# Two blocks of an fp32 MLP computed side by side, in turns between two accumulator banks, with operands moved to multiples of 128 bytes

## What was changed

Two output blocks are computed together: for each block of the contraction, the two high-weight matmuls of one area, the two of the other, then the low-weight matmul of each. PE waits for two weight slots at a time (down2 keeps one slot for both areas). The rows of `w_out` in the stream are reordered for it, ScalarE's casts in down1 follow the new order, and up2 begins with two blocks of the contraction. Five small tiles are allocated after the large ones instead of in front of `inv_wide`, `o_t`, `xt_hi`, `xt_lo`, `w_hi`, `w_lo`.

```diff
--- before.py
+++ after.py
@@ -72,6 +72,7 @@
             return Signal(ctx.enter_context(nc.semaphore(name)))
 
 
+
         k_raw = sb("k_raw", [P, 2, S])
         q_raw = sb("q_raw", [P, 2, 2, Q])
         v_raw = sb("v_raw", [P, 2, KB, D])
@@ -83,11 +84,6 @@
         prob = sb("prob", [P, NP * S])
         big_hi = sb("big_hi", [P, 2 * KB * Q], F32R)
         big_lo = sb("big_lo", [P, 2 * KB * Q], F32R)
-        neg_max = sb("neg_max", [P, NK])
-        row_sum = sb("row_sum", [P, 2, NK])
-        row_inv = sb("row_inv", [P, QUAD])
-        row_cols = sb("row_cols", [P, QUAD])
-        row_tmp = sb("row_tmp", [P, NK])
         inv_rows = nc.dram_tensor("inv_rows", (PAIRS, NK, P), F32).ap()
         inv_wide = sb("inv_wide", [P, Q])
         o_t = [sb(f"o_t{i}", [P, Q]) for i in range(2)]
@@ -97,6 +93,11 @@
         w_lo = sb("w_lo", [P, WR, WT], F32R)
         ident = sb("ident", [P, P])
         ones = sb("ones", [P, P])
+        row_inv = sb("row_inv", [P, QUAD])
+        row_cols = sb("row_cols", [P, QUAD])
+        neg_max = sb("neg_max", [P, NK])
+        row_sum = sb("row_sum", [P, 2, NK])
+        row_tmp = sb("row_tmp", [P, NK])
         gain = sb("gain", [P, NF])
         eps = sb("eps", [P, 1])
         tiny = sb("tiny", [P, 1])
@@ -492,18 +493,19 @@
                 if c == 0:
                     act.wait_ge(gain_in.sem, gain_in.more(16))
 
-                def down1(f, first=False):
-                    for s in range(WR - 1):
-                        act.wait_ge(w_free.sem, w_free.more())
-                        weight_hi(s)
+                def down1(f):
+
+                    if f % 2 == 0:
+                        for t in range(2 * WR - 2):
+                            act.wait_ge(w_free.sem, w_free.more())
+                            weight_hi(t % WR)
                     act.wait_ge(y_full.sem, y_full.more())
                     act.wait_ge(y_done.sem, y_done.more())
                     a.activation(y_raw, others(c, f), ACT.Copy, scale=gain[:, f:f + 1]).then_inc(y_ready.sem, 1)
                     a.activation(y_sq, others(c, f), ACT.Square).then_inc(sq_ready.sem, 1)
-                    weight_hi(WR - 1)
-
-                down1(0, first=True)
-                for f in range(1, NF):
+                    weight_hi(WR - 2 + f % 2)
+
+                for f in range(NF):
                     down1(f)
 
                 def z_high(m):
@@ -763,29 +765,28 @@
                 head_pair()
 
             for c in range(NC):
-                def product(dst, slot, blocks, hi_of, lo_of, first, last, sem):
-
-                    for n, (wcol, k) in enumerate(blocks):
-                        wh = w_hi[:, slot, wcol * P:(wcol + 1) * P]
-                        wl = w_lo[:, slot, wcol * P:(wcol + 1) * P]
-                        mm(dst, wh, hi_of(k), start=first and n == 0, stop=False)
-                        mm(dst, wh, lo_of(k), start=False, stop=False)
-                        done = mm(dst, wl, hi_of(k), start=False, stop=last and n == len(blocks) - 1)
-                    if sem is not None:
-                        done.then_inc(sem.sem, 1)
-
-                def x_of(tensor):
-                    return lambda k: xchunk(tensor, c, k)
-
-                def g_of(tensor):
-                    return lambda k: block(tensor, k)
-
-                def up(slot, dst, ks=range(NF), sem=None):
-                    product(dst, slot, [(k, k) for k in ks], x_of(xt_hi), x_of(xt_lo), ks[0] == 0, ks[-1] == NF - 1, sem)
+                def products(blocks, first, last, sems):
+
+
+                    terms = [(dst, w_hi[:, slot, col * P:(col + 1) * P], w_lo[:, slot, col * P:(col + 1) * P], x_h, x_l)
+                             for dst, slot, col, x_h, x_l in blocks]
+                    for dst, wh, _, x_h, x_l in terms:
+                        mm(dst, wh, x_h, start=first, stop=False)
+                        mm(dst, wh, x_l, start=False, stop=False)
+                    for (dst, _, wl, x_h, _), sem in zip(terms, sems):
+                        done = mm(dst, wl, x_h, start=False, stop=last)
+                        if sem is not None:
+                            done.then_inc(sem.sem, 1)
+
+                def up(slots, dsts, ks=range(NF), sems=(None, None)):
+                    for k in ks:
+                        last = k == NF - 1
+                        products([(dst, slot, k, xchunk(xt_hi, c, k), xchunk(xt_lo, c, k)) for slot, dst in zip(slots, dsts)],
+                                 k == 0, last, sems if last else (None, None))
 
                 def up1(n):
-                    pe.wait_ge(w_ready.sem, w_ready.more())
-                    up(n % WR, mine(c, n % WR), sem=h_full)
+                    pe.wait_ge(w_ready.sem, w_ready.more(2))
+                    up((n % WR, n % WR + 1), (mine(c, n % WR), mine(c, n % WR + 1)), sems=(h_full, h_full))
 
                 if c == 0:
 
@@ -799,57 +800,59 @@
                     pe.wait_ge(t_free.sem, t_free.more(len(GROUPS)))
                     pe.wait_ge(fold_ok.sem, fold_ok.more())
                     values(1, 1)
-                    for n in range(1, WR):
-                        up1(n)
+                    up1(2)
                 else:
                     if c == 1:
                         pe.wait_ge(x_done.sem, x_done.more(NF))
                     pe.wait_ge(gate_free.sem, gate_free.more(2))
                     pe.wait_ge(val_free.sem, val_free.more(2))
-                    for n in range(WR):
-                        up1(n)
-
-                for n in range(WR, N1):
-                    pe.wait_ge(g_raw.sem, g_raw.more())
+                    up1(0)
+                    up1(2)
+
+                for n in range(WR, N1, 2):
+                    pe.wait_ge(g_raw.sem, g_raw.more(2))
                     up1(n)
 
                 def down1(f, first=False):
-                    pe.wait_ge(g_raw.sem, g_raw.more())
+                    pe.wait_ge(g_raw.sem, g_raw.more(2))
                     for s in range(WR):
-                        pe.wait_ge(w_ready.sem, w_ready.more())
+                        pe.wait_ge(w_ready.sem, w_ready.more(2))
                         for i in range(WT // P):
                             k = s * (WT // P) + i
                             if first:
                                 pe.wait_ge(g_full.sem, g_full.more())
-                            product(others(c, f), s, [(i, k)], g_of(big_hi), g_of(big_lo), k == 0, k == N1 - 1,
-                                    (y_full if s == WR - 1 else w_free) if i == WT // P - 1 else None)
+                            sem = (y_full if s == WR - 1 else w_free) if i == WT // P - 1 else None
+                            products([(others(c, f + j), (2 * s + j) % WR, i, block(big_hi, k), block(big_lo, k))
+                                      for j in range(2)], k == 0, k == N1 - 1, (sem, sem))
 
                 if c == 0:
                     pe.wait_ge(fold_ok.sem, fold_ok.more(2))
                 else:
                     pe.wait_ge(o_gone.sem, o_gone.more(NF))
                 down1(0, first=True)
-                for f in range(1, NF):
-                    down1(f)
-
-                early, rest = range(NF - 1), range(NF - 1, NF)
-                pe.wait_ge(yx_full.sem, yx_full.more(NF - 1))
-                for p in range(WR - 1):
-                    pe.wait_ge(w_ready.sem, w_ready.more())
-                    up(p, up2_bank(c, p), early)
+                down1(2)
+
+                early, third, rest = range(NF - 2), range(NF - 2, NF - 1), range(NF - 1, NF)
+                pe.wait_ge(yx_full.sem, yx_full.more(NF - 2))
+                for p in (0, 2):
+                    pe.wait_ge(w_ready.sem, w_ready.more(2))
+                    up((p, p + 1), (up2_bank(c, p), up2_bank(c, p + 1)), early)
+                pe.wait_ge(yx_full.sem, yx_full.more())
+                for p in (0, 2):
+                    up((p, p + 1), (up2_bank(c, p), up2_bank(c, p + 1)), third)
                 pe.wait_ge(sqsum_ok.sem, sqsum_ok.more())
                 mm(others(c, 3), ones[:, :], y_sqsum, start=True, stop=True).then_inc(rms_full.sem, 1)
                 pe.wait_ge(yx_full.sem, yx_full.more())
-                for p in range(WR - 1):
-                    up(p, up2_bank(c, p), rest, val_full if p % 2 else gate_full)
-                for p in range(WR - 1, 2 * N2):
-                    pe.wait_ge(w_ready.sem, w_ready.more())
-                    if p == 2 * WR - 1:
+                for p in (0, 2):
+                    up((p, p + 1), (up2_bank(c, p), up2_bank(c, p + 1)), rest, (gate_full, val_full))
+                for p in range(WR, 2 * N2, 2):
+                    pe.wait_ge(w_ready.sem, w_ready.more(2))
+                    if p == 2 * WR - 2:
                         pe.wait_ge(rms_free.sem, rms_free.more())
                     if p >= 2 * WR:
-                        free = val_free if p % 2 else gate_free
-                        pe.wait_ge(free.sem, free.more())
```

(17 more changed lines are left out.)

## The computation

```python
q_pool = q.reshape(B, H, S // 2, 2, D).mean(axis=3)        # B, H, S, D = 2, 8, 1152, 64
attn = softmax(q_pool @ k^T / sqrt(D))
x = (attn @ v), heads side by side                          # 1152 tokens x 512
h = x @ w_in                                                # 512 -> 2048   (up1)
g = np.maximum(h, 0.0) + np.log1p(np.exp(-np.abs(h)))       # softplus
y = g @ w_out                                               # 2048 -> 512   (down1)
yn = y / sqrt(mean(y * y) + 1e-6) * rms_g
gate = yn @ w_gate;  val = yn @ w_val                       # 512 -> 1536   (up2)
z = gate * (1.0 / (1.0 + np.exp(-gate))) * val
out = z @ w_out2                                            # 1536 -> 512   (down2)
```

## Where the time went without the edit

| what | before |
|---|---|
| time of the profiled execution, its span | 683.86 us, 682.0 us |
| PE busy | 667.4 us, 98% |
| PEld, DVE, ACT, POOL busy | 96%, 63%, 61%, 68% |
| chain that ended last | PE 94%, of it 63% in the three matmuls of the MLP products |
| granted clock of TensorE | 0.9 or more in all 40 slices |
| matmuls of xt and of big_hi with w_hi, mean | 0.336 and 0.337 us |
| weight loads of w_hi (MLP), of vv (attention), mean | 0.188, 0.189 to 0.190 us |
| PE matmuls seen in 432 to 442 us (down1), 515 to 525 us (down2) | 60, 59 |
| softplus (L479), cast of g (L482), mean | 0.493, 0.517 us |
| cast of y to xt_hi on VectorE (L642), mean | 0.361 us |

### One profiled run, no edit

The page is one execution under the profiler, slowest core; times in us unless marked ns, Lnnn a source line. Parts: engine busy times, 40 slices in busy tenths (PEclk is TensorE's granted clock), DMA queues, the critical chain, the costliest instruction groups (busy, mean ns, idle before and its releaser), DMA issues.

```text
span 682.0 us, 11148 instructions
## 1 busy us (share of the span) xinstructions
PE 667.4 (98%) x4162; PEld 657.6 (96%) x4162; DVE 431.8 (63%) x590; ACT 417.2 (61%) x748; POOL 461.3 (68%) x454
## 2 busy tenths in 40 slices
PE   4999999999999999999999999999999999999998
PEld 3999999999999989999999999999999999999998
DVE  3889898988989865511799056214993364137961
ACT  3888797888878876643554456435444565354541
POOL 4887978878788546675665766666666666666653
PEclk9999999999999999999999999999999999999999
DMA  7635437072553223444444464444454544434432
GB/s 177 150 87 132 118 74 176 21 189 69 123 125 69 81 85 103 135 119 131 127 124 124 134 172 127 125 126 123 128 133 125 171 124 125 133 100 151 127 97 89
DMA packets 41781, 82.62 MB, mean 121 GB/s; under 512 B 6400, under 2 KB 8576, under 8 KB 41728
## 3 DMA queue, kind: packets, MB, share of 16 engines
q1 hardware_dynamic: 39632, 79.19, 43.7%
q10 hardware_dynamic: 2096, 2.72, 1.2%
HBM read 79.50 MB, written 2.40 MB: 120 GB/s over the span
## 4 chain that ended last, share of the span: by engine, by line
PE 94%; ACT 2%; DVE 1%; DMA 1%; POOL 1%; issue 0%; SPq 0%; POOLq 0%
PE ps L771 21%; PE ps L773 21%; PE ps L772 21%; PE ps L737 10%; PE ps L724 10%; PE ps L714 6%; PE ps L715 6%; DMA q_raw<-in_qT 1%; ACT big_hi L414 1%; ACT prob L418 1%; DVE prob L566 0%; DVE big_lo L573 0%; DVE prob L688 0%; ACT w_hi L408 0%; PE ps L841 0%
## 5 line engine op out<-in xcount | busy, mean ns | idle before, releaser
L384 POOL TENSOR_TENSOR w_lo<-k_raw,w_hi 128x512 fp32r<-128x512 f32 x204 | 268.3, 1323 | 161.2 <-ACT w_hi L408 161.1
L408 ACT CAST w_hi<-k_raw 128x512 fp32r<-128x512 f32 x204 | 125.2, 619 | 135.1 <-PE ps L773 123.1
L771 PE MATMUL ps<-xt_hi,w_hi 128*128 128x384 f32 x480 | 161.3, 336 | 0.0
L772 PE MATMUL ps<-xt_lo,w_hi 128*128 128x384 f32 x480 | 160.4, 334 | 0.0
L773 PE MATMUL ps<-xt_hi,w_lo 128*128 128x384 f32 x480 | 160.3, 334 | 0.0
L566 DVE TENSOR_SCALAR_CACHE_REDUCE prob<-ps 128x1152 f32<-128x1152 f32 x72 | 97.7, 1356 | 25.9 <-PE ps L715 23.2
L771 PE MATMUL ps<-big_hi,w_hi 128*128 128x384 f32 x336 | 113.2, 337 | 0.0
L773 PE MATMUL ps<-big_hi,w_lo 128*128 128x384 f32 x336 | 112.9, 336 | 0.0
L772 PE MATMUL ps<-big_lo,w_hi 128*128 128x384 f32 x336 | 112.9, 336 | 0.0
L414 ACT CAST big_hi<-ps 128x512 fp32r<-128x512 f32 (+1 forms) x144 | 89.1, 641 | 36.9 <-PE ps L724 35.8
L573 DVE TENSOR_TENSOR big_lo<-ps,big_hi 128x512 fp32r<-128x512 f32 (+1 forms) x144 | 102.2, 750 | 1.4 <-ACT big_hi L414 0.2
(11 more groups left out here) (64 smaller groups left out, 925.1 us busy)
## 6 DMA issues: line engine op xcount, KB each, us to landing
k_raw<-in_w_stream SPq DMA_DIRECT2D x204, 256.0 KB, 2.7
k_raw<-in_kT SPq DMA_DIRECT2D x31, 288.0 KB, 4.5
q_raw<-in_qT SPq DMA_DIRECT2D x30, 288.0 KB, 5.6
v_raw<-in_v SPq DMA_DIRECT2D x16, 288.0 KB, 6.0
out_x<-prob ACTq DMA_DIRECT2D x12, 192.0 KB, 3.6
inv_wide<-inv_rows SPq DMA_DIRECT2D x8, 144.0 KB, 4.1
inv_wide<-inv_rows SPq DMA_DIRECT2D x8, 128.0 KB, 3.6
inv_rows<-row_cols SPq DMA_DIRECT2D x32, 1.1 KB
```

Source lines behind the costliest of these rows:

```text
L384: g.tensor_tensor(w_lo[:, s, :], w_raw[:, s, :], w_hi[:, s, :].bitcast(F32), ALU.subtract).then_inc(w_ready.sem, 1)
L408: a.copy(w_hi[:, s, :], w_raw[:, s, :]).then_inc(whi_ok.sem, 1)
L771: mm(dst, wh, hi_of(k), start=first and n == 0, stop=False)
L772: mm(dst, wh, lo_of(k), start=False, stop=False)
```

## Forecast, written ahead of the run

TensorE, without slack, was taken to bound the kernel; waits of 8.5 us per chunk, 25 us in all, plus about 2 us for the first chunk and the end, gave 710 us, 8 in 10 between 700 and 717.

## Measured

Run time went up by 4.6%.

The kernel took 716.3 us (median of 4 runs, 711.94 to 720.74) against 684.65 us: slower, ratio 1.0456, 95% interval 1.0428 to 1.0484. The profiled execution took 717.3 us, its span is 715.5 us, and TensorE's granted clock was 0.986 on average over it (1.0 before). The other three runs had 0.979 (720.74 us), 0.995 (711.94 us) and 0.988 (715.3 us).

What follows compares the result with a forecast made beforehand.

Steps and rivals of the forecast that it cites:

- Taking turns between two banks and starting at multiples of 128 bytes do not speed up a matmul: All matmuls: no faster from turns or alignment; one starts every 0.1735 us in one bank or changing banks.
- the path to 678 us: Rival: the 13 ns excess comes from accumulating into one area; turns give back up to 32 us; faster 0.05.
- In steady state two slots are refilled in time: Away from four places per chunk: one cast and two subtractions, 3.3 us plus hops, fit in 24 matmuls, 4.16 us.
- The second slot comes late at the end of a down pair: End of each down pair: second slot waits behind both outputs' activations and VectorE work, with hops about 5.5 us.
- 1.4 us lost after the first pair: After the first down pair: 4.16 us of work cover the late second slot, 1.4 us lost.
- After the second it had 3.4: After the second down pair: only 12 matmuls (2.08 us) cover the late second slot, 3.4 us lost.
- When the first two up2 blocks end: End of first two up2 blocks: six matmuls (1.04 us) cover 3.3 us and hops, 2.5 us lost.
- some four misses of 0.3 us per chunk: In up1: ScalarE's line and a subtraction narrowly miss 4.16 us, 0.3 us lost, some four times.
- 4.06 and hops: In up1: two softplus, one cast of g, two weight casts and a subtraction in line, 4.06 us and hops.
- 8.5: Each chunk: waits at its four places sum to 8.5 us, 25 us in all.
- about 2 us for the two: First chunk's last normalisation of x on GpSimd and two copies behind the last matmul: about 2 us added.
- 684.65 + 25.5 + 2: Whole kernel: time before, chunk waits (25 us in all) and about 2 us for first chunk and end; forecast 710 us.

## Looking back

### Why the prediction was right

The main cause: TensorE, which had no slack before, now waits at three places of each chunk for the second of two weight slots that come free together. All waits cost 24 us (708.2 us with the three waits filled with further matmuls, against 683.88 us without the change), some 20 of them at these three places, and the fall of the clock after them another 8 us (716.3 us without that filling). With the hand-over from the first MLP's down projection to the second MLP done one block after the other again, and nearly all of the turns and the whole alignment kept, the kernel took 692.13 us.

Point by point, as the prediction had it:

- Taking turns between two banks and starting at multiples of 128 bytes do not speed up a matmul. Right. Away from the waits the changed kernel starts one every 0.173 us as before (470.32, 470.50, 470.67 us in its trace). The alignment alone measured 683.62 against 683.88 us. So the path to 678 us, by which the 13 ns beyond 0.160 us would come from accumulating in one area, is not there: this excess stays when the areas alternate. What it comes from, no run shows.
- In steady state two slots are refilled in time. Right, but by little. In up1 (the first MLP's up projection) of the changed kernel the first softplus of a pair began at 417.12 us and the second subtraction ended at 421.05, while the next but one pair could begin at 417.09 + 24 x 0.1735 = 421.25 us.
- The second slot comes late at the end of a down pair, because its cast stands behind both outputs' activations and VectorE's work between them, about 5.5 us. Right: 5.15 us in the trace. The prediction had 1.4 us lost after the first pair; the gap was 0.69 us. After the second it had 3.4; the gap was 2.93 us. Each gap costs some 0.28 us beyond its length, because the matmuls on its two sides don't overlap and the one behind it is followed after 0.28 us instead of 0.173 (459.79 and 460.07 us), so the losses were about 1.0 and 3.2 us. With the casts moved ahead of the activations the gap of 2.93 us fell to 1.33 us and the kernel took 703.93 us.
- When the first two up2 blocks end, six matmuls cover one cast and two subtractions, 2.5 us lost. Right: the gap was 2.07 us in every chunk, a loss of about 2.35.
- In up1 some four misses of 0.3 us per chunk. Wrong. In the second and third chunk there were none. The five operations in line, 0.49 + 0.61 + 0.51 + 0.50 + 0.62 = 2.73 us by their rows, took ScalarE 2.31 us from 417.12 to 419.43, because each starts before the one in front of it is shown as ended; with the subtractions behind them the chain took 3.93 us, not 4.06 and hops. The sum of durations was too long for that chain.
- So the waits of a chunk came to 7.23 us, and not 8.5: with the waits filled a chunk took 149.50 us, before the change 142.27; three chunks make 21.7 of the 24 us. In them is a gap of 0.20 us in down2 (the second MLP's down projection) that the prediction did not have. Most of the other 2.6 us is in the first chunk, where GpSimd's work on x stands between two subtractions: gaps of 1.46 and 0.49 us there. The end of the kernel is some 0.4 us longer. The prediction had about 2 us for the two.
- Missing from the sum: the clock. The prediction counted idle time as if the matmuls behind it ran at full speed. In the second and third chunk the granted clock was 0.50 for 5.9 us after the gap of 2.93 us, and the matmuls started 0.32 us apart instead of 0.173 (477.58 to 483.50 us); behind the next gap it was 0.60 for 4 us. That made 8.1 us (good to about 0.8, the difference between the kernel before beside the one measurement, 684.65 us, and beside the other, 683.88). The trace agrees: its chunks took 152.13 and 153.63 us, 2.6 and 4.1 more than with the waits filled. It differs from run to run: 711.94 us at a mean clock of 0.995, 720.74 us at 0.979.

The two errors, 1.3 us per chunk too much for the waits and 8 us too little for the clock, partly cancel; the measured time is 6.3 us above the forecast one. The prediction's own terms, 684.65 + 25.5 + 2, make 712 us and not the 710 it gave. With the clock kept whole the kernel took 708.2 us, so the waits were sized well; that 716.3 us still fell below 717 is in part luck, since the sum had no term for the clock, and two of the four runs (717.3 and 720.74 us) lay above.

On the clock the Trainium skill, "TensorE: Matmul & The Clock Gate", section "HAM oscillation — how this bites in real kernels", says that waits of the matmul engine can throw it back to half its clock, so that the next burst starts slowly. The trace agrees: 0.50 behind the gap of 2.93 us, and 1.000 over the whole span when the waits were filled. Behind the same gap of 2.93 us in the first chunk the granted clock was 1.00 and the matmuls after the first started 0.17 to 0.18 us apart, so a gap of that length did not always cost the clock.

### What to carry to other kernels

On an engine with no slack, grouping work makes the resources come free in groups as well: before pairing blocks, count at each change of stage how much work still covers the refill of both buffers, and through what each refill has to queue on the engine that does it. The steady state can fit (here by 0.2 us) while the hand-overs don't. Where the matmul engine comes to wait for microseconds, add the clock to the sum; further matmuls in such a wait bring that part back, and moving the refill ahead of other work on its engine brings back part of the wait (here 1.6 of 2.93 us).

### What the hardware showed beyond expectation

- A wait of 2.93 us can cost almost as much again behind it: at 0.50 of the clock 18 matmuls started 0.32 us apart, 18 x 0.147 = 2.6 us more than at the full clock. At 0.32 us a start every 384 columns is just 384 / 1.2 GHz; at the full clock a start takes 0.173 us, 13 ns more than 384 / 2.4 GHz = 0.160.
- The Trainium skill, "TensorE: Matmul & The Clock Gate", section "Wait — 56ns, not 53.3ns?", gives the columns over 1.2 GHz for the lower level and the columns over 2.4 GHz plus about 2.5 ns for the upper one. The first agrees with the 0.32 us here; the second is less than the 13 ns that the matmuls of 384 columns with fp32r operands show in the traces of this case.
- VectorE's sum of squares, the add behind each output, took 553 ns on average before and 1268 ns after the change; the long ones ran beside GpSimd's subtractions (1.62 us from 476.32, beside 1.36 us from 476.16). Whether the one slows the other was not tried, and no gap of PE hung on the long ones. With the casts moved ahead of the activations the long one was another, the subtraction for `xt_lo` on VectorE (1.52 us from 454.81, beside two of GpSimd's from 453.27): there it stood in the chain ahead of the casts for which a gap of 0.32 us was left.
